# A gated linear attention followed by two expert layers: attention stages of later units moved one step earlier

**Profile.** How to read it: one execution, slowest core, us unless ns; L and a number is a source line. 1 busy time by engine, 2 the same in 40 slices (tenths; PEclk the granted TensorE clock), 3 DMA queues, 4 the chain that set the end, 5 groups by cost and what they waited for, 6 DMA issues and landing times.

```text
span 926.8 us, 14324 instructions
## 1 busy us (share of the span) xinstructions
PE 905.2 (98%) x5774; PEld 760.8 (82%) x5774; DVE 449.4 (48%) x614; ACT 301.0 (32%) x561; POOL 293.8 (32%) x267
## 2 busy tenths in 40 slices
PE   8889989999999999999999999999999999999998
PEld 8888978887887888788888888888888888888886
DVE  6885755555655555555335543333333333333332
ACT  3532322223232322332245443232332332332322
POOL 3422222222222222222234334234243343343322
PEclk9999999999999999999999999999999999999999
DMA  9421211211111111110213200010100100100101
GB/s 293 145 68 50 78 40 40 67 39 40 49 40 39 40 39 43 47 57 1 69 35 96 75 1 1 1 35 0 35 1 1 35 0 1 35 1 1 34 1 35
DMA packets 31987, 39.47 MB, mean 43 GB/s; under 512 B 2097, under 2 KB 25137, under 8 KB 31921
## 3 DMA queue, kind: packets, MB, share of 16 engines
q1 hardware_dynamic: 31920, 38.55, 13.7%
HBM read 33.82 MB, written 4.72 MB: 42 GB/s over the span
## 4 chain that ended last, share of the span: by engine, by line
PE 88%; DVE 5%; issue 1%; ACT 1%; DVEq 0%
PE y_ps L727 13%; PE y_ps L729 13%; PE y_ps L728 13%; PE h_ps L727 10%; PE h_ps L729 9%; PE h_ps L728 9%; PE a_ps L728 3%; PE a_ps L727 3%; PE a_ps L729 3%; PE a_ps L668 2%; PE a_ps L690 2%; DVE prod L514 2%; PE a_ps L685 2%; PE t_ps L728 1%; PE t_ps L727 1%; PE t_ps L729 1%
## 5 line engine op out<-in xcount | busy, mean ns | idle before, releaser
L352 POOL TENSOR_TENSOR g_lo<-g,g_hi 128x512 fp32r<-128x512 f32 (+1 forms) x208 | 255.8, 1230 | 585.4 <-ACT g_hi L439 585.3
L727 PE MATMUL y_ps<-g_lo,w_hi 128*128 128x512 f32 (+1 forms) x624 | 233.6, 374 | 1.1 <-POOL g_lo L352 0.9
L729 PE MATMUL y_ps<-g_hi,w_lo 128*128 128x512 f32 (+1 forms) x624 | 232.9, 373 | 0.0
L728 PE MATMUL y_ps<-g_hi,w_hi 128*128 128x512 f32 (+1 forms) x624 | 232.8, 373 | 0.0
L432 ACT ACTIVATE g<-h_ps 128x512 f32<-128x512 f32 (+1 forms) x151 | 83.5, 553 | 338.7 <-PE h_ps L729 332.9
L727 PE MATMUL h_ps<-x_lo,w_hi 128*128 128x512 f32 (+1 forms) x453 | 174.7, 386 | 11.8 <-DVE x_lo L566 10.1
L579 DVE SCALAR_TENSOR_TENSOR g<-g 128x512 f32<-128x512 f32 x96 | 66.4, 692 | 227.6 <-ACT g L432 227.6
L729 PE MATMUL h_ps<-x_hi,w_lo 128*128 128x512 f32 (+1 forms) x453 | 167.5, 370 | 0.0
L728 PE MATMUL h_ps<-x_hi,w_hi 128*128 128x512 f32 (+1 forms) x453 | 167.2, 369 | 0.0
L727 PEld LDWEIGHTS y_ps<-g_lo,w_hi 128*128 128x128 f32 x624 | 117.9, 189 | 22.9 <-issue 1.4
L728 PEld LDWEIGHTS y_ps<-g_hi,w_hi 128*128 128x128 f32 x624 | 117.9, 189 | 20.7
(11 more groups left out here) (85 smaller groups left out, 835.1 us busy)
## 6 DMA issues: line engine op xcount, KB each, us to landing
qk_sb<-qk SPq DMA_DIRECT2D x24, 448.0 KB, 3.9
y_all<-w SPq DMA_DIRECT2D x16, 384.0 KB, 8.3
alpha_sb<-decays SPq DMA_DIRECT2D x24, 224.0 KB, 3.1
v_sb<-v SPq DMA_DIRECT2D x24, 192.0 KB, 3.8
y<-y_all SPq DMA_DIRECT2D x18, 256.0 KB, 2.5
qk_sb<-w SPq DMA_DIRECT2D x8, 384.0 KB, 3.2
alpha_sb<-w SPq DMA_DIRECT2D x4, 384.0 KB, 2.9
att<-w SPq DMA_DIRECT2D x4, 384.0 KB, 2.9
```

The source lines that it names most:

```text
L352: nc.gpsimd.tensor_tensor(g_lo[:, s % G_RING, 0:w_], g32[:, s % G32_RING, 0:w_], g_hi[:, s % G_RING, 0:w_].bitcast(F32), ALU.subtract).the ...
L727: nc.tensor.matmul(out_, wh, lo, start=start, stop=False)
L728: nc.tensor.matmul(out_, wh, hi, start=False, stop=False)
L729: last = nc.tensor.matmul(out_, wl, hi, start=False, stop=stop)
```

**Starting point.**

| what | value |
|---|---|
| time, median of three | 929.42 us |
| span of the profiled execution | 926.8 us |
| TensorE matmul busy | 905.2 us (98%) |
| VectorE busy | 449.4 us (48%) |
| ScalarE busy | 301.0 us (32%) |
| GpSimd busy | 293.8 us (32%) |
| share of the chain that ended last on TensorE | 88% |
| share of it on VectorE | 5% |
| distance between starts of consecutive matmuls, 512 columns | 0.23 us |
| the same, 256 columns | 0.12 us |

**Computes.**

```python
for t in range(S):                                   # attention, per batch and head
    state = alpha[t][:, None] * state + outer(k[t], v[t])
    y[t] = q[t] @ state
h = x @ moe_w_in                                     # first layer, x: 3072 x 384
g = max(h, 0) + moe_alpha * min(h, 0)
x = g @ moe_w_out
h = x @ moe2_w_in                                    # second layer
g = where(h >= 1, h, where(h <= -1, 0, (h + 1) ** 2 / 4))
return g @ moe2_w_out
```

**Change tried.** The turn of each unit but the first two is planned for steps 0, 4, 8, 12 of the block before its own in place of 1, 5, 9, 13 (for a block of two units 8 and 12 in place of 9 and 13). Decay, scores and mix keep their distance of five, two and one steps ahead of the turn.

```diff
 PLAN = {}
 for _n in range(1, N1):
     for _j in range(SIZES[_n]):
-        _u, _turn = STARTS[_n] + _j, FT * (_n - 1) + 13 - 4 * (SIZES[_n] - 1 - _j)
+        _u, _turn = STARTS[_n] + _j, FT * (_n - 1) + 12 - 4 * (SIZES[_n] - 1 - _j)
         for _stage, _lag in (("decay", 5), ("scores", 2), ("mix", 1), ("turn", 0)):
             PLAN.setdefault(_turn - _lag, []).append((_stage, _u))
```

**Forecast.** TensorE, busy 98% of the span, was taken to bound the kernel, so only its standstills at block edges count. Terms -13 + 16 + 6 + 1 = +10 gave 938.5 us, 80% range 931.5 to 943.

**Effect.** Run time went up by 1.1%.

| | before | after |
|---|---|---|
| time, median | 929.42 us | 939.62 us (937.6 to 939.93) |
| ratio, 95% interval | | 1.0106 [1.0094, 1.0118] |
| span of the profiled execution | 926.8 us | 937.7 us |
| TensorE busy | 905.2 us | 909.8 us |
| mean granted clock | 0.996 | 0.991 |

A forecast was written before the change was run, and what follows sets the result against it.

The forecast's parts named there:

- What the change removes: At five block edges, x_lo waits behind the next decay in VectorE's queue: 10.1 us, plus 3.2 us of clock, about -13.
- The new wait: At five block edges TensorE waits 3.1 us for copy_y behind the moved decay, somewhat more at the first: about +16.
- The clock: Behind the new waits TensorE's clock drops, costing 1.5 us each: up to +7.5, likely four of five, +6.
- Scores moved ahead of the first product: In narrow blocks, scores now ahead of the next block's first product wait 0.5 us twice: +1 us.
- The way to the other side: VectorE drains sooner, clock never drops: new waits about 9 us against 13 saved, 925.5 us; chance of faster 0.08.

**Why the kernel became slower, and why the prediction was right.**

**The main cause, shown.** At five edges between blocks VectorE held the copy of one accumulator (y_ps1) behind a decay (4.9 us long at the first edge, 6.0 to 6.2 us at the others) that the change had moved from step 0 of a block to step 15 of the block before, right ahead of that copy in its queue. TensorE waited 15.9 us for it. With the same schedule and only the decay issued behind the copy the kernel took 915.8 us in place of 939.6; with the copy given to ScalarE and the decay left alone it took 915.9. The Trainium skill, page "TensorE: Matmul & The Clock Gate", section "Architectural detail: the array is 16× 32×32, not 1× 128×128", says that VectorE's queue is strictly first in, first out. The trace agrees: y_ps1 was complete before 225.20 us and its copy began at 230.53, with VectorE busy all the while.

**What the change removes: right.** The forecast was 10.1 us of waits for x_lo, which in the kernel before is made behind the next unit's decay in VectorE's queue, and 3.2 us of lowered clock behind them. The row of 10.1 us vanished. The kernel before with no stage moved, only that decay issued behind x_lo, gained 13.5 us (929.2 to 915.7). That also shows that x_lo was late because of the queue, not because of its transposes and its copy.

**The new wait: right in place and size.** The forecast was 3.1 us at each edge, somewhat more at the narrow first, 16 us in all. Measured: 3.33, 3.54 and three times 3.02 us, 15.9 in all. The sum worked because it put three ends on one time axis, counted from the end of the block's last product: the activation's end (-0.6), plus the decay as the trace had it, plus the copy, against TensorE's own way to that accumulator (+3.1). The two edges with narrow tiles were not worked out, only said to be somewhat longer.

**The clock: right, slightly small.** The forecast was 1.5 us at four of five edges, 6 us. With TensorE kept busy during the wait the kernel took 933.0 us, 6.7 less. The clock fell to half behind four of the five waits and stayed at 1.00 behind one, so the count was met; that is luck, since two lowered clocks behind two waits of 2.73 us do not give four in five. At the first edge it stayed low for 5.7 us in place of 3.2, and so "1.5 us each" was too small there.

**Scores moved ahead of the first product: small and oversized.** The forecast was +1 us for scores that wait for x_lo in narrow blocks; these waits rose by 0.3 us (2.3 to 2.6).

**The way to the other side did not come, but its ingredient was real.** It was that the decay drains in 4.9 us and the clock never drops, for 925.5 us. At the first edge the decay did take 4.9 us, and TensorE still waited 3.33 us, as its own matmuls there are of 256 columns and it came to the accumulator sooner. With only the second unit's decay moved and the rest as before, the decay took 5.1 us at a wide edge, TensorE came at least 1.1 us later because mix stood before it, the waits for the copy were 2.4 us in place of 15.9, and the time was 932.3 us, 3 above the kernel before in place of 10. In the changed kernel the turn's transposes are short (0.35 us against 1.4), the next g_lo comes earlier and meets the decay, and the full 6.1 us apply. The forecast took 6.2 from an edge where GpSimd met the decay in the same way, which is why it held; it did not work out where g_lo would start at the new place, so that much is luck.

**Net.** The forecast was 938.5 us and the kernel took 939.6. By term: -13.5 (waits and clock removed) + 15.9 (the copy) + 6.7 (clock) + 0.3 = +9.4 us by these runs; measured +10.2. The rest of 0.8 us is within what the clock does from run to run: one run of the changed kernel took 937.6 us, at a mean clock of 0.994, the others 939.4 to 939.9 at 0.991.

**The better version.** Moving only each block's last unit one step earlier took 914.6 us, 1.6% under the kernel before: x_lo is then ahead of the next decay in the queue, and the second unit's decay stays behind the copy. Moving all stages two steps took 920.6 us. Putting back the second unit's decay alone took 923.9 us and all decays 950.9 us, because scores two steps behind a decay wait for q and k.

**What to carry to other kernels.**

When work is shifted by a step in a schedule with several in-order queues, look at every queue for what now stands directly ahead of a short instruction that TensorE waits for; a long one of 6 us there costs even though the engine is only 48% busy. Moving one piece within a queue can be enough: here it gave 915.7 us with no stage moved to another step, where moving the whole schedule by one step gave 939.6 and by two 920.6. A step of slack has to be counted in the time of that step (here 4.1 us wide, 2.2 us narrow), with everything that stands in it.

**What the runs showed of the hardware.**

The same VectorE product (L528, two inputs in SBUF) took 0.68 us alone and 1.75 us when GpSimd's g_lo had begun 0.05 us before it, while g_lo kept its 1.26 to 1.29 us. In the trace after the change all 14 products that met a g_lo so took 1.75 to 1.78 us, and the other 10 took 0.68 or 0.69. The Trainium skill, page "SBUF — State Buffer", section "Who interferes with whom", states that VectorE and GpSimd share a pair of ports under an exclusive lock. The traces agree: each of the 14 ended 0.54 or 0.55 us behind its g_lo. And where a product (L526) had begun first, it was g_lo that took longer, 1.66 us, as in the kernel before with only each block's last unit moved:

```profile
200.76 0.69 DVE L526 TENSOR_TENSOR qk_sb<-qk_sb,inv 112x512 f32<-112x512 f32 x1
200.95 1.66 POOL L352 TENSOR_TENSOR g_lo<-g,g_hi 128x512 fp32r<-128x512 f32 x1 [1.45 <-ACT g_hi L439]
```

That the second of the two waits wholly and is not just slowed is not shown: about 1.23 us of g_lo were left each time.

Behind three waits of the same length, 3.02 us, the clock went three ways: it had fallen before the wait was over (0.53 over the next 3.2 us), it fell 1.3 us after it and then stayed at 0.51 for 3.5 us, and it did not fall. Matmuls of 512 columns then started 0.43 us apart at the low level (granted clock 0.50, 1.2 GHz) and 0.23 at the high one (2.4 GHz). Waits of 1.54 us, before the change, were followed by a clock of 1.00. Waits of 2.73 us were followed by 0.52 and 0.55 over 3.2 us in the kernel before, but the second of them by 1.00 in the trace of the run with only the second unit's decay moved. So the length of a wait does not decide alone; what does was not isolated here. Filler matmuls of 2.8 us in waits of about 3 us kept the clock at 1.000 throughout and won 6.7 us.
